# Handovers inside the GEMMs, a shorter routing round, and another order of the first loads

## The edit

The y turns, the slot logits and the x turns of the next expert move inside the GEMMs, and each hT block is waited for on its own. The totals and the token search of a round, and the first five small matmul groups of the next, sit in the second GEMM. The count at the threshold is taken only in the last round; in the others the last digit step gives it. Some steps of the token numbers move to GpSimd (`thirds`). At the start, v comes in three parts by ScalarE's queue, one of the moves of k goes from VectorE to GpSimd, and the first window sums are split around the scores of tile 2.

```diff
-R_STEPS = 51
+R_STEPS, R_MORE = 43, 1
 FB = 22
 UNITS = 7
...
-H_AT = {1: 5, 4: 6, 5: 7, 6: 8, 9: 9, 10: 10, 11: 11, 14: 12, 15: 13, 16: 14, 19: 15, 20: 16, 21: 17, 24: 18, 27: 19}
-Y_AT = {6: FIND}
+THIS_H = {5: 6, 7: 7, 9: 8, 12: 9, 14: 10, 16: 11, 19: 12, 21: 13, 23: 14, 26: 15, 28: 16, 30: 17}
+NEXT_H = {2: 5}
+THIS_Y = {2: TOTALS, 10: FIND}
+NEXT_Y = {15: 0, 17: 1, 19: 2, 22: 3}
+YT0, YT1, HID, YT2, YT3, PHI, TL, TE = 1, 2, (3, 7, 9, 10, 12, 13, 14, 15), 4, 5, 6, 8, 11
+Y0, Y1, XTURN, Y2 = 16, 17, (18, 19, 20, 21), 22
...
             load_q(0, 0)
-            load_vw(0, 0)
-            load_vw(0, 1)
...
             load_q(0, 1)
...
+            pool.wait_ge(k_in[1], 16)
+            g.tensor_copy(kwin[0][:, 2:4, :, 0:LP], view(k_s, 2 * SP_, [[SP_, 2], [QW, NW], [1, LP]])
+                          ).then_inc(kwin_moved[1], 1)
...
+            def thirds(k, reuse):
+
+                step = k * 5
+
+                def go(n, inst):
+                    inst.then_inc(s["third_step"], 1)
+                    pool.wait_ge(s["third_step"], step + n)
+
+                pool.wait_ge(s["slot_known"], k + 1)
+                pool.sem_inc(s["pool_passed"], 1)
+                for j, lo in enumerate((1, P, 2 * P, 3 * P)):
+                    t = g.tensor_scalar(atleast[:, j, :], slot[:, :], float(lo), None, ALU.is_ge)
+                go(1, t)
+                go(2, g.tensor_tensor(inthird[:, :, :], atleast[:, 0:TB, :], atleast[:, 1:TB + 1, :], ALU.subtract))
+                go(3, g.tensor_tensor(inthird[:, 0, :], inthird[:, 0, :], atleast[:, TB, :], ALU.add))
+                if reuse:
+                    pool.wait_ge(s["ids_found"], k)
+                for hv in range(2):
+                    go(4 + hv, g.tensor_tensor(tok3[:, :, :, hv], view(inthird, 0, [[1, TT], [TT, TB]]),
+                                               view(tokid, hv, [[2, TT], [0, TB]]), ALU.mult))
...
             score(0)
             score(1)
             pe.wait_ge(s["const_step"], made["avgw"])
-            sum_windows(0, 7)
+            sum_windows(0, 7, 0, 4)
+            sum_windows(0, 7, 4, 8)
             score(2)
+            sum_windows(0, 7, 8, NW)
             join_windows(0, 7)
...
-            def experts(k, f, search, settle, last=False):
+            def experts(k, first, search, settle, ahead, last=False):
 
                 def fl(n):
-                    return fill(k, n, f)
-
-                if search:
-                    route(k + 1, 0)
-                if not f:
-                    after(fl, k, search)
-                elif search:
-                    route(k + 1, 1)
-                    route(k + 1, 2)
-                pe.wait_ge(s["rows_in"], k * 48 + 48)
-                turned(xg, 0, 1, None if f else fl(4))
-                turned(xg, 1, 0, None if f else fl(5))
-                if search:
-                    route(k + 1, 3)
-                turned(xg, 2, 1, fl(6))
-                turned(xg, 3, 0, fl(7))
-                if not f:
-                    pe.wait_ge(s["drained"], fl(8))
-                    turn_logits(fl(5))
-                if search:
-                    route(k + 1, 4)
+                    return fill(k, n)
+
+                def hid(fc):
+                    return fc + 5 if first else fl(HID[fc])
+
                 pe.wait_ge(s["w1_in"], k * 16 + 16)
-                pe.wait_ge(s["drained"], fl(9))
                 for fc in range(FC):
-                    if fc == 2 and not f:
-                        turn_exps(k - 1)
                     if fc >= 2:
-                        pe.wait_ge(s["drained"], fl(fc + 9 if fc < 4 else fc + 10))
+                        pe.wait_ge(s["drained"], hid(fc - 2))
                     for c in range(DC):
+                        if fc == 0:
+                            pe.wait_ge(s["drained"], c + 1 if first else fill(k - 1, XTURN[c]))
                         i = mm(ps[:, 2 + fc % 2, 0:CAP], lhsT=w1s[:, c, fc * P:(fc + 1) * P], rhs=xT[:, c, :],
                                start=c == 0, stop=c == DC - 1)
                         n = fc * DC + c + 1
                         if c == DC - 1:
                             i.then_inc(s["filled"], 1)
-                        if n == 14 and not f:
-                            soft_sum(fl(13))
-                        if n in H_AT and (search if H_AT[n] < AT_TAU else settle):
-                            route(k + 1, H_AT[n])
+                        if n in NEXT_H and search and not first:
+                            route(k + 1, NEXT_H[n])
+                        if n == 3 and not first:
+                            turn_y(0, fill(k - 1, Y2))
+                            turn_y(1, fill(k - 1, Y2))
+                        if n == 5 and not first:
+                            turn_y(2, fl(YT0))
+                            turn_y(3, fl(YT1))
+                        if n == 7 and not first:
+                            slot_logits(fl(YT3))
+                        if n == 9 and not first:
+                            turn_logits(fl(PHI))
+                        if n == 17 and not first:
+                            turn_exps(k - 1)
+                        if n == 19 and not first:
+                            soft_sum(fl(TE))
+                        if n in THIS_H and search:
+                            route(k + 1, THIS_H[n])
+                        if n == 24 and settle and not search:
+                            route(k + 1, AT_TAU)
                 pe.wait_ge(s["w2_in"], k * 16 + 16)
-                pe.wait_ge(s["drained"], fl(19))
-                if not f:
+                if not first:
                     pe.wait_ge(s["soft_added"], k)
                 for j in range(TB):
                     for fc in range(FC):
+                        if j == 0:
+                            pe.wait_ge(s["drained"], hid(fc))
                         i = mm(ps[:, 4 + j, :], lhsT=hT[:, fc, j * P:(j + 1) * P], rhs=w2s[:, fc, :],
                                start=fc == 0, stop=fc == FC - 1)
                         n = j * FC + fc + 1
                         if fc == FC - 1:
                             i.then_inc(s["filled"], 1)
-                        if n in Y_AT and settle:
-                            route(k + 1, Y_AT[n])
+                        if n in THIS_Y and settle:
+                            route(k + 1, THIS_Y[n])
+                        if n in NEXT_Y and ahead:
+                            route(k + 2, NEXT_Y[n])
+                        if n == 21 and settle:
+                            pe.wait_ge(s["rows_in"], (k + 1) * 48 + 48)
+                            turn_x(0, None if first else fl(TE))
+                            turn_x(1, None if first else fl(TL))
+                        if n == 23 and settle:
+                            turn_x(2, fl(XTURN[0]))
+                            turn_x(3, fl(XTURN[1]))
...
+                if ahead:
+                    route(k + 2, 4)
+
+            for n in range(6):
+                route(1, n)
+            pe.wait_ge(s["rows_in"], 48)
+            turn_x(0, None)
+            turn_x(1, None)
+            turn_x(2, 1)
+            turn_x(3, 2)
+            experts(0, True, True, True, True)
+            with pe.Fori(1, E - 3) as k:
+                experts(k, False, True, True, True)
+            experts(E - 3, False, True, True, False)
+            experts(E - 2, False, False, True, False)
+            experts(E - 1, False, False, False, False, True)
...
             act.wait_ge(k_in[0], 16)
+            for i in range(3):
+                act.dma_start(vwin[0][0:LP, 4 * i:4 * i + 4, :], vw[0, :, 4 * i:4 * i + 4, :]).then_inc(vf_in[i], 16)
...
             spread()
-            exps(0, range(H))
+            exps(0, range(H // 2))
             keep_windows(0, 7)
+            exps(0, range(H // 2, H))
             exps(1, range(H))
...
                 for j in range(TB):
-                    drain(fl(20 + j), yb[:, j, :], ps[:, 4 + j, :])
+                    if j == TB - 1 and not last:
+                        for c in range(DC):
+                            take_x(fl(XTURN[c]), c)
+                    take_out(fl((Y0, Y1, Y1 + 1 if last else Y2)[j]), j)
...
             for hv in range(2):
                 kmaxes(0, hv)
-            dve.wait_ge(k_in[1], 16)
-            w.tensor_copy(kwin[0][:, 2:4, :, 0:LP], view(k_s, 2 * SP_, [[SP_, 2], [QW, NW], [1, LP]])
-                          ).then_inc(kwin_moved[1], 1)
+            dve.wait_ge(s["eps_set"], 1)
             dve.wait_ge(s["const_step"], made["mask"])
-            for n in range(3):
+            for n in range(2):
                 masks(n)
                 tops_of(n)
             keep_vsum(0, 7)
+            masks(2)
+            tops_of(2)
...
+                def found():
+
+                    dve.wait_ge(s["ids_found"], k + 1)
+                    if k_no is None or k_no > 1:
+                        dve.wait_ge(s["lg_out"], k * (TB * 16) - TB * 16)
+                    if k_no != 0:
```

(171 more changed lines are left out.)

161 lines of the change are left out of this document (84 added, 77 removed).

## The computation

```python
# attention: 4 batches, 8 heads, 768 positions, head width 64
k_sum = k.reshape(B, H, nb, block, D).max(axis=3)     # block 32
v_sum = v.reshape(B, H, nb, block, D).mean(axis=3)
scores_all = concatenate([where(|i-j| < 16, q @ k.T / 8, -1e9), q @ k_sum.T / 8 + log(32)])
x = softmax(scores_all) @ concatenate([v, v_sum])
# experts: E = 8, hidden F = 1024, cap = 384 tokens each
logits = x @ w_gate
for idx in argsort(-logits.flatten()):
    tok, e = idx // E, idx % E
    if assigned[tok] >= 0 or counts[e] >= cap: continue
    assigned[tok] = e; counts[e] += 1
for e in range(E):
    out[assigned == e] = relu(x[assigned == e] @ w1[e]) @ w2[e]
# slots: 8 experts of 4 slots, on y = out
logits = y @ phi
slot_in = softmax(logits, axis=0).T @ y
slot_out[e] = relu(slot_in[e] @ w1b[e]) @ w2b[e]
result = softmax(logits, axis=1) @ slot_out
```

## The kernel as it stood

| | |
|---|---|
| median of 3 runs | 716.79 us (714.69 to 721.67) |
| the profiled execution | 719.08 us |
| span of its profile | 717.3 us |
| PE busy | 609.7 us (85%) |
| DVE busy | 331.1 us (46%) |
| ACT busy | 204.5 us (29%) |
| POOL busy | 112.2 us (16%) |
| mean granted clock of TensorE | 0.939 |

### One profiled run, no edit

The page is one execution under the profiler, slowest core; times in us unless marked ns, Lnnn a source line. Parts: engine busy times, 40 slices in busy tenths (PEclk is TensorE's granted clock), DMA queues, the critical chain, the costliest instruction groups (busy, mean ns, idle before and its releaser), DMA issues.

```text
span 717.3 us, 12296 instructions
## 1 busy us (share of the span) xinstructions
PE 609.7 (85%) x4588; PEld 334.1 (47%) x4588; DVE 331.1 (46%) x851; ACT 204.5 (29%) x683; POOL 112.2 (16%) x151
## 2 busy tenths in 40 slices
PE   1889999972159999999999999999998998997973
PEld 1457676751035454444445445445444545443322
DVE  5468888945754724624624724634530410001304
ACT  3549787850011131122112103103103103111103
POOL 3234450301020102012012012012011011001000
PEclk9979999995559999999999999999999999999986
DMA  9946783118540442333324223033043036116948
GB/s 267 321 141 206 206 260 98 59 62 360 226 161 1 143 175 83 118 133 147 117 74 206 73 88 120 15 146 120 0 161 121 14 147 238 70 48 238 398 210 351
DMA packets 18938, 109.76 MB, mean 153 GB/s; under 512 B 2257, under 2 KB 6993, under 8 KB 13521
## 3 DMA queue, kind: packets, MB, share of 16 engines
q1 hardware_dynamic: 12752, 96.21, 36.7%
q0 software_dynamic: 2688, 6.69, 3.4%
q10 hardware_dynamic: 3456, 6.29, 2.4%
HBM read 96.21 MB, written 12.98 MB: 152 GB/s over the span
## 4 chain that ended last, share of the span: by engine, by line
PE 71%; DVE 12%; DMA 6%; ACT 5%; issue 3%; POOL 1%; SPq 0%; DVEq 0%; ACTq 0%; POOLq 0%
PE ps L773 26%; PE ps L788 23%; DMA units<-v 3%; PE ps L687 2%; DMA vwin<-vw 2%; DVE hit L1179 2%; PE ps L581 2%; PE ps L537 2%; PE ps L564 2%; PE ps L840 2%; ACT sc L909 2%; PE ps L547 2%; DVE sc L1072 2%; ACT xT L967 1%; PE ps L574 1%
## 5 line engine op out<-in xcount | busy, mean ns | idle before, releaser
L773 PE MATMUL ps<-xT,w1s 128*128 128x384 f32 x512 | 193.5, 511 | 1.0 <-ACT xT L967 1.0
L788 PE MATMUL ps<-w2s,hT 128*128 128x512 f32 x384 | 169.4, 596 | 4.8 <-ACT hT L967 3.6
L788 PEld LDWEIGHTS ps<-w2s,hT 128*128 128x128 f32 x384 | 71.4, 190 | 92.8 <-issue 86.8
L773 PEld LDWEIGHTS ps<-xT,w1s 128*128 128x128 f32 x512 | 89.4, 191 | 46.5 <-issue 7.0
L967 ACT ACTIVATE hT<-ps 128x384 f32<-128x384 f32 x64 | 31.4, 491 | 172.5 <-PE ps L773 172.5
L909 ACT ACTIVATE sc<-sc,nmax 128x120 f32<-128x120 f32 x192 | 73.4, 387 | 8.4 <-DVE nmax L1079 8.4
L476 POOL DMA_INDIRECT xg<-x_rows,idx x24 | 27.5, 1147 | 250.2 <-DVE idx L1260 211.0
L967 ACT ACTIVATE yb<-ps 128x512 f32<-128x512 f32 x24 | 14.3, 597 | 162.0 <-PE ps L788 162.0
L1186 DVE CAST tally<-ps 128x32 f16<-128x32 f32 (+1 forms) x42 | 7.7, 183 | 81.0 <-PE ps L647 81.0
L967 ACT ACTIVATE xT<-ps 128x384 f32<-128x384 f32 x60 | 27.1, 489 | 58.3 <-PE ps L687 58.0
L1179 DVE TENSOR_TENSOR hit<-rm,piv 128x768 bf16<-128x768 f32 (+1 forms) x35 | 39.1, 1118 | 1.2
(11 more groups left out here) (227 smaller groups left out, 700.2 us busy)
## 6 DMA issues: line engine op xcount, KB each, us to landing
units<-v SPq DMA_DIRECT2D x11, 2048.0 KB, 11.9
w1s<-w SPq DMA_DIRECT2D x8, 2048.0 KB, 7.3
w2s<-w SPq DMA_DIRECT2D x8, 2048.0 KB, 7.5
vwin<-vw SPq DMA_DIRECT2D x4, 1536.0 KB, 14.7
x_rows<-xo ACTq DMA_DIRECT2D x24, 256.0 KB, 3.4
k_s<-kT SPq DMA_DIRECT2D x3, 1600.0 KB, 8.7
w<-v SPq DMA_DIRECT2D x2, 2048.0 KB, 7.9
out<-units SPq DMA_DIRECT2D x8, 512.0 KB, 4.6
```

What stands on the lines that cost most here:

```text
L773: i = mm(ps[:, 2 + fc % 2, 0:CAP], lhsT=w1s[:, c, fc * P:(fc + 1) * P], rhs=xT[:, c, :], start=c == 0, stop=c == DC - 1)
L788: i = mm(ps[:, 4 + j, :], lhsT=hT[:, fc, j * P:(j + 1) * P], rhs=w2s[:, fc, :], start=fc == 0, stop=fc == FC - 1)
```

## Forecast, written ahead of the run

The prediction took TensorE to bound the expert stage. From 716.8 us it took 14 (handovers), 4 (first routing) and 3 (start), and added 2 (later token search): about 698 us, range 688 to 709.

## Measured

Run time went down by 4.2%.

The changed kernel took 686.24 us (median; 682.66 to 688.88), against 716.43 us before: a ratio of 0.958, with a 95% interval of 0.954 to 0.962. That is 30 us less, where 19 us were forecast.

A forecast was written before the change was run, and what follows sets the result against it.

The forecast's parts named there:

- The expert handovers: Expert stage, seven handovers: all waits fall behind matmuls of the neighbouring GEMM, so about 14 us leave the path.
- The rest of the stage is its own matmuls, and the change removes hardly any of those: Expert stage on TensorE: beyond about 14 us idle, the time is matmuls that the change hardly reduces.
- four rows: TensorE's largest idle rows in the expert stage: yb and xT drains, last hT, first routing hits; 3.5 + 4.4 + 2.5 + 3.5 us.
- The charge of 2 us: Second GEMM: token search moves from 6th to 10th step, 3.4 us later; 0.3 us charged per expert, 2 us in all.
- The first routing: Before the first expert, where nothing hides the routing: threshold counting and small operations go, hot comparison stays; 4 us less.
- The shorter settling: First routing: counting at the threshold goes, 1.3 us net, and about 0.2 us in each of four digit steps.
- The nine small operations of 0.2 us: First routing, after the counting at the threshold: some nine operations of about 0.2 us each leave the path.
- The start of attention: Window sums waited until 19.9 us for all of vw; split loading and tile 2's score between them give about 3 us less.
- Loaded in thirds beside the queries: Start of attention: vw loaded in thirds, with tile 2's score between the window sums, for about 3 us less.
- The end: Its awaited load starts only when the last expert's buffers are free, so it was expected to shift along.

## Looking back

### Why the prediction was wrong

The forecast was 19 us less, and 30 us were measured. The direction and the place were right; the size of the main term was not.

**The expert handovers: forecast 14 us, less 2 us for a later token search; measured 23.7 us.** This is the main cause of the outcome: transposing (turning) the outputs y and the rows x and scoring the slots inside the GEMMs, and no longer between those of one expert and the next. With these matmuls alone put back between the GEMMs the kernel took 705.0 us, 19.5 us more than a kernel of the same job with all of the change in the experts (685.5 us), and the stretch of seven experts grew from 360.7 to 380.9 us. Putting the routing back around the turns as well, with the one wait for all of the first GEMM's result, added 2.4 us more. With all of that back, the shorter routing rounds alone left the stretch 1.1 us shorter than before.

The step that failed is "The rest of the stage is its own matmuls, and the change removes hardly any of those". The prediction took TensorE's idle column as all that a handover costs. Over the whole stretch the idle time fell by 15.3 us (16.9 to 1.6), a little over the 14 us, which came from four rows and a shorter window. The other 8.4 us were counted as busy, for the same number of matmuls at the same full clock: three turns held the path for 0.56 us where a copy waited for their result, while six take 0.66 us inside a GEMM. With the turns and slot logits alone put back, the busy time rose again by 8.4 us (359.1 to 367.4) and the idle time by 11.8 us. So the 8.4 us belong to where these matmuls stand, and that is shown. That they are the ends of short groups, in a chain of turn, copy, turn, is how the lines read; it was not measured turn by turn. The Trainium skill ("TensorE: Matmul & The Clock Gate", section "Step-by-step: what each phase is for") says that the drain of one matmul overlaps the fill of the next, and that an isolated one can't hide its drain; the 0.56 and 0.66 us agree in kind. The Trainium skill ("Perfetto Trace Analysis", section "Identifying the Most-Contended Engine") says that the busy share of matmuls is not a good measure of how close a kernel is to the roofline; the 8.4 us that fell away with no fewer matmuls agree.

A better sum starts from the handover's own length in the chain of waits, 7.7 us, which the trace before showed. What its matmuls cost inside a GEMM only the trace after shows: 3.6 us for turns and slot logits, and 1.0 us for the five small groups of the routing (0.29 + 0.16 + 0.11 + 0.29 + 0.15). That leaves 3.0 us, and 21 us over seven handovers. With the 3.6 us that TensorE waited for the whole result of the first GEMM, and less the new wait of 1.6 us, it makes 23 us, close to the 23.7 us measured.

The charge of 2 us came near by luck. It stood for gathered rows that arrive late because the token search comes later, and TensorE never waited for those: 0.0 us before the turns of x. The 1.6 us of idle time that are left in the stretch are another wait, that of the search itself for GpSimd's token numbers. In the kernel with the old handover, totals and search at their old places too, it was 0.0 us, with GpSimd doing the same work.

**The first routing: forecast 4 us, measured 2.2 us up to the first matmul of an expert.** The shorter settling came as forecast: expert 0 was known 23.8 us after the first reduction of the logits, where it had been 25.9 us (162.70 to 188.58; 156.07 to 179.88). The nine small operations of 0.2 us behind it were to give the other 1.8 us, and that step failed. Four comparisons of the token slots, moved to GpSimd, don't run beside VectorE's large comparison (hot, 3.4 us): they took 4.2 us beside it and 1.0 us when it was made to wait, and the search came 6.3 us after the slots either way. With floats in place of integers they still took 4.2 us. The Trainium skill ("SBUF — State Buffer", section "SBUF: two separate sides") says that a VectorE operation with two SBUF inputs and a GpSimd operation that reads SBUF lock each other out for the whole instruction; the 4.2 and 1.0 us agree.

**The start of attention: forecast 3 us, none measured that stands out of the noise.** With the old start put back the changed kernel took 685.5 us, 0.957 of the kernel before, where the whole change gave 0.958; the new start alone took the kernel before to 0.998 of its time (0.995 to 1.001). These intervals alone would allow 3 us, but the traces show 0.2 us: the first weighted sum began at 31.5 us, where it had been 31.7 us. The step "Loaded in thirds beside the queries" counted on an early end of the load of v. But ScalarE issues the thirds only after the first part of k is in, at 5.3 us. The last third landed at 23.3 us, where the whole had been in at 19.9 us, and the join of the sums waits for it.

**The first GEMM of expert 0 and the end: not in the forecast, 2.7 and 1.2 us.** The first GEMM starts at half clock in both. Before, the granted clock was still 0.50 up to 216 us, 5 us into the GEMM; after, it rose in the window from 204 to 206 us, 2 to 4 us into it. How much of the 2.7 us is that clock was not separated. The end moved with the experts, as the prediction said.

**The range.** It ended at 688 us, 2 us above the median. The 2.9 us of idle time left out and the 8.4 us counted busy, with the 2.7 and 1.2 us above, are 15.2 us more than forecast; the start, the routing and the search took 4.4 us of that back (3.0 + 1.8 - 0.4), which leaves 10.8 us. With the 19 us forecast that makes 29.8 us, and the medians differ by 30.2 us. The terms come from one profiled execution each, and the 6.6 us by which attention ended earlier are left out of them, as most of those belong to the execution and not to the change; so that the two agree this closely is partly luck.

### What to carry to other kernels

Price a handover by its length in the chain of waits, less what its instructions cost when they stand inside a long stream of the same engine; the idle column alone left out 8.4 us here, which it counted as busy. Where one engine turns, another copies and the first goes on, move each turn a few matmuls into the neighbouring GEMM. Before splitting a load on another queue, look at what its issue waits for and when its last part lands, and before moving small work to GpSimd, look at what VectorE does at that moment.

### What the runs showed of the hardware

TensorE's granted clock fell to half in attention in some executions and not in others. The same window of 6 us, first in the kernel before, then in the changed kernel:

```profile
48.00:54.00 6.00, 6.00 (x47) 2.87 (x40) 1.48 (x2) 1.42 (x3) 0.67 (x1) 0.59 0.65 211
```

```profile
48.00:54.00 6.00, 5.85 (x142) 4.69 (x136) 5.03 (x10) 5.97 (x29) 0.00 (x0) 1.00 0.87 334
```

Of the six profiled executions in the table of stretches, the kernel before and three experiments (old start, turns back, new start only) had the fall, and ended attention at 159.4 to 162.7 us; the changed kernel and the one with the whole handover back had not, and ended it at 156.1 and 155.2 us. With the new start alone, the two that fell ended attention 3.5 to 5.8 us after the two that did not. Up to the end of attention the changed kernel and the one with the turns back issue the same instructions, and only the second fell. So most of the 6.6 us between the first two profiles belongs to the execution and not to the change. Other runs of one kernel differ in the same way: the changed kernel took 682.66 us at a mean granted clock of 0.954 and 688.88 us at 0.935. What sets the fall off was not tried. Both profiles with the old start of attention had it, and that the start plays a part in how often it comes is not ruled out.
